# A second layer with seven block products for eight, and the leaky step in one VectorE instruction

### What is the reference?

```python
def reference(q, k, v, alpha, moe_w_in, moe_w_out, moe2_w_in, moe2_w_out):
    # B, H, S, D = 4, 8, 768, 48; 3072 tokens, d_model 384, d_ff 2048, all float32
    for t in range(S):
        state = alpha[:, :, t, :, None] * state + einsum('bhd,bhe->bhde', k[:, :, t], v[:, :, t])
        y[:, :, t] = einsum('bhd,bhde->bhe', q[:, :, t], state)
    x = y.transpose(0, 2, 1, 3).reshape(B * S, H * D)
    h = x @ moe_w_in                                   # first layer
    g = where(h >= 1, h, where(h <= -1, 0, (h + 1) ** 2 / 4))
    x = g @ moe_w_out
    h = x @ moe2_w_in                                  # second layer
    g = maximum(0.01 * h, h)
    return g @ moe2_w_out
```

### What was edited?

The second layer is rebuilt around periods. A period takes 512 tokens (even and odd ones, 256 each) and 256 hidden units. Of its 2x3x2 blocks the 2x2x2 corner is done by Strassen's scheme in Winograd's form with seven products for eight, the other four as before; up and down have 11 products each. `XT1` to `XT4`, `XD3`, `S1` to `S4` and `GT1` to `GT4` are sums and differences of blocks of x, the weights and g. The mixed weights are made once, during the first layer, in 16 pieces (sums on VectorE, `hi` on ScalarE, `lo` on GpSimd), stored in DRAM; those of the up half are streamed, one piece a period, and those of the down half are loaded once. The down products of period p - 2 stand between the up products of period p, in five portions. ScalarE copies three partial sums and one finished block out of PSUM, VectorE adds partial sums to three blocks, and `leaky` is one instruction for each block. The second layer's `leaky_step`, `lo_step`, `x2_step` and weight splitting are gone. SBUF of the first layer is reused.

```diff
+UNIT = PT
+MIXED = 9
+TILES = PARTS // 2
+PERIODS = TILES * STEPS
+STREAM = 3
...
+            def load_wi(p):
+                if p < 2:
+                    pool.wait_ge(comb_stored, 16 * PIECES)
+                elif p == 2:
+                    pool.wait_ge(down_done, LAYER)
+                else:
+                    pool.wait_ge(y_full, p - STREAM + 1)
+                nc.gpsimd.dma_start(wi_piece(p), wc_dram[WI, p % STEPS]).then_inc(wi_loaded[p % STREAM], 16)
+
...
+            def comb_hi_step(i):
+                source = raw2[:, i % 2, :].rearrange("p (a b) -> p a b", a=6)
+                act.wait_ge(sum_ready, 4 * (i + 1))
+                if i:
+                    act.wait_ge(comb_stored, 16 * i)
+                for to, of in ((slice(0, 1), source[:, 0:1]), (slice(1, 5), source[:, 2:6]), (slice(5, 9), sums)):
+                    nc.scalar.activation(comb_hi[:, to], of, ACT.Copy).then_inc(comb_hi_ready, 1)
+
...
+            def gb_hi_step(p):
+                act.wait_ge(g12_ready, p + 1)
+                act.wait_ge(g11_ready, p + 1)
+                act.wait_ge(g22_ready, p + 1)
+                act.wait_ge(g21_ready, p + 1)
+                if p >= 2:
+                    act.wait_ge(mixed_down_done, p - 1)
+                nc.scalar.activation(g_mixed(p, True)[:, 0:4], g_in[:, p % 2], ACT.Copy).then_inc(gb_hi_ready, 1)
+
+            def gt_hi_step(p):
+                act.wait_ge(g_summed, 3 * (p + 1))
+                nc.scalar.activation(g_mixed(p, True)[:, 4:8], g_mix, ACT.Copy).then_inc(gt_hi_ready, 1)
+
+            def final_step(u):
+                act.wait_ge(mixed_down_done, STEPS * (u + 1))
+                if u:
+                    act.wait_ge(out_stored, 16 * u)
+                else:
+                    act.wait_ge(x2_stored[1], 16 * TILES)
+                nc.scalar.activation(o2[:, 4], total(C31), ACT.Copy).then_inc(final_copied, 1)
+                nc.scalar.activation(o2[:, 5], total(C32), ACT.Copy).then_inc(final_copied, 1)
+
+            def period(p):
+                u, j = divmod(p, STEPS)
+                act.wait_ge(p1_done, p + 1)
+                if p:
+                    act.wait_ge(h11_ready, p)
+                nc.scalar.activation(partial[:, 0], acc_x, ACT.Copy).then_inc(p1_copied, 1)
+                if p:
+                    gb_hi_step(p - 1)
+                act.wait_ge(u2_done, p + 1)
+                if p:
+                    act.wait_ge(h12_ready, p)
+                nc.scalar.activation(partial[:, 1], acc_x, ACT.Copy).then_inc(u2_copied, 1)
+                if p:
+                    gt_hi_step(p - 1)
+                act.wait_ge(u3_done, p + 1)
+                if p:
+                    act.wait_ge(h22_ready, p)
+                nc.scalar.activation(partial[:, 2], acc_x, ACT.Copy).then_inc(u3_copied, 1)
+                act.wait_ge(c21_done, p + 1)
+                if p >= 2:
+                    act.wait_ge(gb_lo_ready, p - 1)
+                nc.scalar.activation(g_in[:, p % 2, GB21], acc_x, ACT.Copy).then_inc(c21_copied, 1)
+                if p == 0:
+                    out_step(PARTS - 1)
+                if j in (3, 4, 5) and u + 1 < TILES:
+                    x_mixed_step(u + 1, j - 3)
+                if j == 1 and u:
+                    final_step(u - 1)
 
...
-            def leaky_step(G):
-                dve.wait_ge(v_ready, G + 1)
-                dve.wait_ge(g_lo_ready, G - 1)
-                nc.vector.tensor_tensor(g_f[:, G % 2, :], hid[:, G % 2, :], act_v[:, G % 2, :],
-                                        ALU.max).then_inc(g_ready, 1)
...
+            def sum_step(i):
+                part = raw2[:, i % 2, :].rearrange("p (a b) -> p a b", a=6)
+                w11, w21 = part[:, 0], part[:, 1]
+                w12, w22 = (part[:, 2], part[:, 3]) if i < STEPS else (part[:, 3], part[:, 4])
+                dve.wait_ge(raw2_loaded[i % 2], 16 * (i // 2 + 1))
+                if i:
+                    dve.wait_ge(comb_lo_ready, 3 * i)
+                nc.vector.tensor_tensor(sums[:, 0], w21, w22, ALU.add).then_inc(sum_ready, 1)
+                nc.vector.tensor_tensor(sums[:, 2], w11, w21, ALU.subtract).then_inc(sum_ready, 1)
+                dve.wait_ge(sum_ready, 4 * i + 1)
+                nc.vector.tensor_tensor(sums[:, 1], sums[:, 0], w11, ALU.subtract).then_inc(sum_ready, 1)
+                dve.wait_ge(sum_ready, 4 * i + 3)
+                nc.vector.tensor_tensor(sums[:, 3], w12, sums[:, 1], ALU.subtract).then_inc(sum_ready, 1)
+
+            def x_sum_step(u, stage):
+                dve.wait_ge(x2_loaded, 32 * (u + 1))
+                if u:
+                    dve.wait_ge(x_mixed_hi, 3 * u)
+                mix = [by_token(x_mix[:, i]) for i in range(5)]
+                if stage == 0:
+                    nc.vector.tensor_tensor(mix[0], x2_in[:, 0, :, :, 1], x2_in[:, 0, :, :, 0],
+                                            ALU.subtract).then_inc(x_summed, 1)
+                    nc.vector.tensor_tensor(mix[2], x2_in[:, 1, :, :, 1], x2_in[:, 0, :, :, 1],
+                                            ALU.subtract).then_inc(x_summed, 1)
+                else:
+                    dve.wait_ge(x_summed, 5 * u + 1)
+                    nc.vector.tensor_tensor(mix[1], x2_in[:, 1, :, :, 1], mix[0], ALU.subtract).then_inc(x_summed, 1)
+                    nc.vector.tensor_tensor(mix[4], x2_in[:, 2, :, :, 0], x2_in[:, 2, :, :, 1],
+                                            ALU.subtract).then_inc(x_summed, 1)
+                    dve.wait_ge(x_summed, 5 * u + 3)
+                    nc.vector.tensor_tensor(mix[3], x2_in[:, 1, :, :, 0], mix[1], ALU.subtract).then_inc(x_summed, 1)
+
+            def x_mixed_lo_step(u, stage):
+                dve.wait_ge(x_mixed_hi, 3 * u + stage + 1)
+                hi, lo = x_mixed(u, True).bitcast(F32), x_mixed(u, False)
+                units = ((XB11, XB31 + 1), (XB22, XB32 + 1), (XT1, XD3 + 1))[stage]
+                if stage < 2:
+                    source = x2_in[:, :, :, :, 0] if stage == 0 else x2_in[:, 1:KD, :, :, 1]
+                    nc.vector.tensor_tensor(lo[:, units[0]:units[1]].rearrange("p k (r t) -> p k r t", r=2), source,
+                                            hi[:, units[0]:units[1]].rearrange("p k (r t) -> p k r t", r=2),
+                                            ALU.subtract).then_inc(x_mixed_lo, 1)
+                else:
+                    nc.vector.tensor_tensor(lo[:, units[0]:units[1]], x_mix, hi[:, units[0]:units[1]],
+                                            ALU.subtract).then_inc(x_mixed_lo, 1)
+
+            def leaky(ready, out_ap, in_ap):
+                nc.vector.scalar_tensor_tensor(out_ap, in_ap, 0.01, in_ap, ALU.mult, ALU.max).then_inc(ready, 1)
+
+            def g_sum_step(p):
+                b = g_in[:, p % 2]
+                dve.wait_ge(g11_ready, p + 1)
+                dve.wait_ge(g22_ready, p + 1)
+                dve.wait_ge(g12_ready, p + 1)
+                if p:
+                    dve.wait_ge(gt_hi_ready, p)
+                nc.vector.tensor_tensor(g_mix[:, 0:2], b[:, GB12:GB22 + 1], b[:, GB11:GB12 + 1],
+                                        ALU.subtract).then_inc(g_summed, 1)
+                dve.wait_ge(g_summed, 3 * p + 1)
+                nc.vector.tensor_tensor(g_mix[:, 2], b[:, GB22], g_mix[:, 0], ALU.subtract).then_inc(g_summed, 1)
+                dve.wait_ge(g_summed, 3 * p + 2)
+                dve.wait_ge(g21_ready, p + 1)
+                nc.vector.tensor_tensor(g_mix[:, 3], b[:, GB21], g_mix[:, 2], ALU.subtract).then_inc(g_summed, 1)
+
+            def gb_lo_step(p):
+                dve.wait_ge(gb_hi_ready, p + 1)
+                nc.vector.tensor_tensor(g_mixed(p, False)[:, 0:4], g_in[:, p % 2],
+                                        g_mixed(p, True)[:, 0:4].bitcast(F32), ALU.subtract).then_inc(gb_lo_ready, 1)
+
+            def gt_lo_step(p, half):
+                dve.wait_ge(gt_hi_ready, p + 1)
+                at = 4 + 2 * half
+                nc.vector.tensor_tensor(g_mixed(p, False)[:, at:at + 2], g_mix[:, 2 * half:2 * half + 2],
+                                        g_mixed(p, True)[:, at:at + 2].bitcast(F32),
+                                        ALU.subtract).then_inc(gt_lo_ready, 1)
+
+            def final_step(u, stage):
+                if stage == 0:
+                    dve.wait_ge(totals_ready, 2 * u + 1)
+                    if u:
+                        dve.wait_ge(out_stored, 16 * u)
+                    else:
+                        dve.wait_ge(x2_stored[0], 16 * TILES)
+                        dve.wait_ge(x2_stored[1], 16 * TILES)
+                    nc.vector.tensor_copy(final[:, 2], total(Q1)).then_inc(final_added, 1)
+                    dve.wait_ge(final_added, 8 * u + 1)
+                    nc.vector.tensor_tensor(o2[:, 0], total(Q2), final[:, 2], ALU.add).then_inc(final_added, 1)
```

(201 more changed lines are left out.)

361 lines of the change are left out of this document (210 added, 151 removed).

### What did one profiled run look like?

How to read it: one execution, slowest core, us unless ns; L and a number is a source line. 1 busy time by engine, 2 the same in 40 slices (tenths; PEclk the granted TensorE clock), 3 DMA queues, 4 the chain that set the end, 5 groups by cost and what they waited for, 6 DMA issues and landing times.

```text
span 896.6 us, 21338 instructions
## 1 busy us (share of the span) xinstructions
PE 881.1 (98%) x9264; PEld 866.3 (97%) x9264; DVE 430.9 (48%) x637; ACT 319.9 (36%) x505; POOL 221.2 (25%) x167
## 2 busy tenths in 40 slices
PE   5899999999999999999999999999999999999998
PEld 4899999999999999999999999999999999999998
DVE  6985555555555555555437633333333333323332
ACT  3643333333333233332336533333333333333332
POOL 4783343333333333333326600000000000000000
PEclk9999999999999999999999999999999999999999
DMA  7622122121212221222313301101100110110000
GB/s 266 230 83 78 48 69 72 52 84 55 66 48 66 61 66 48 78 66 61 124 37 124 107 1 37 36 1 37 37 21 17 37 36 2 36 37 1 18 19 19
DMA packets 23998, 53.34 MB, mean 59 GB/s; under 512 B 2656, under 2 KB 3040, under 8 KB 23904
## 3 DMA queue, kind: packets, MB, share of 16 engines
q1 hardware_dynamic: 23904, 51.98, 18.1%
HBM read 42.53 MB, written 9.44 MB: 58 GB/s over the span
## 4 chain that ended last, share of the span: by engine, by line
PE 98%; DVE 1%; issue 0%; ACT 0%; DVEq 0%
PE hid L607 45%; PE acc L627 44%; PE att L680 4%; PE att L656 3%; PE att L667 1%; PE att L643 1%; DVE h_t L437 0%; PE acc L656 0%; DVE wi_lo L524 0%; PE acc L643 0%; DVE hid L501 0%; ACT act_v L332 0%; DVE qk_in L456 0%; DVE x_lo L487 0%; ACT x_hi L363 0%
## 5 line engine op out<-in xcount | busy, mean ns | idle before, releaser
L607 PE MATMUL hid<-x_hi,wi_hi 128*128 128x256 f32 x1152 | 323.8, 281 | 4.9 <-DVE wi_lo L524 3.2
L627 PE MATMUL acc<-g_hi,wo_hi 128*128 128x256 f32 x1152 | 319.7, 278 | 0.0
L607 PE MATMUL hid<-x_lo,wi_hi 128*128 128x256 f32 x1152 | 319.2, 277 | 0.0
L607 PE MATMUL hid<-x_hi,wi_lo 128*128 128x256 f32 x1152 | 319.1, 277 | 0.0
L627 PE MATMUL acc<-g_lo,wo_hi 128*128 128x256 f32 x1152 | 318.1, 276 | 0.0
L627 PE MATMUL acc<-g_hi,wo_lo 128*128 128x256 f32 x1152 | 318.0, 276 | 0.0
L607 PEld LDWEIGHTS hid<-x_hi,wi_hi 128*128 128x128 f32 x1152 | 216.9, 188 | 12.3 <-issue 9.7
L607 PEld LDWEIGHTS hid<-x_hi,wi_lo 128*128 128x128 f32 x1152 | 217.2, 189 | 0.0
L607 PEld LDWEIGHTS hid<-x_lo,wi_hi 128*128 128x128 f32 x1152 | 217.0, 188 | 0.0
L627 PEld LDWEIGHTS acc<-g_hi,wo_hi 128*128 128x128 f32 x1152 | 216.3, 188 | 0.2 <-DVE g_lo L518 0.2
L627 PEld LDWEIGHTS acc<-g_lo,wo_hi 128*128 128x128 f32 x1152 | 216.3, 188 | 0.0
(11 more groups left out here) (68 smaller groups left out, 465.5 us busy)
## 6 DMA issues: line engine op xcount, KB each, us to landing
raw<-w_dram SPq DMA_DIRECT2D x32, 384.0 KB, 4.2
a_in<-alpha_dram SPq DMA_DIRECT2D x24, 258.5 KB, 3.0
qk_in<-k_dram SPq DMA_DIRECT2D x24, 256.0 KB, 2.6
qk_in<-q_dram SPq DMA_DIRECT2D x24, 256.0 KB, 2.7
v_in<-v_dram SPq DMA_DIRECT2D x24, 256.0 KB, 2.9
x_scratch<-o_sb SPq DMA_DIRECT2D x12, 384.0 KB, 3.6
qk_in<-x_scratch SPq DMA_DIRECT2D x12, 384.0 KB, 3.4
out_dram<-o_sb SPq DMA_DIRECT2D x11, 384.0 KB, 2.6
```

What stands on the lines that cost most here:

```text
L607: last = nc.tensor.matmul(hid[:, G % 2, sub * PT:(sub + 1) * PT], wt[:, f, s * P:(s + 1) * P], x[:, part % 2, f, :], start=(f == 0 and n = ...
L627: last = nc.tensor.matmul(acc[:, o, 0:PT], wt[:, 2 * j + sub, o * P:(o + 1) * P], g[:, G % GB, sub * PT:(sub + 1) * PT], start=(j == 0 and ...
```

### How long did it take before?

| | |
|---|---|
| median of 3 runs | 898.65 us (896.57 to 898.99) |
| profiled execution, its own time | 898.43 us |
| span of the profiled execution | 896.6 us |
| TensorE matmuls (PE) | 881.1 us busy, 98%, 9,264 instructions |
| TensorE weight loads (PEld) | 866.3 us, 97% |
| VectorE (DVE) | 430.9 us, 48%, 637 instructions |
| ScalarE (ACT) | 319.9 us, 36% |
| GpSimd (POOL) | 221.2 us, 25% |
| DMA | 53.34 MB, mean 59 GB/s |
| chain that ended last | PE 98%, DVE 1% |
| granted TensorE clock, mean | 0.998 |

### What was expected?

TensorE was taken to bound the kernel: 898.65 us less 32.6 for 288 fewer matmuls, plus 18 (10 of tile waits, 4 in period 1, 4 at the end), gave 884 us, range 870 to 904.

### What happened to the run time?

The edit cost 1.1% of the run time.

| | before | changed |
|---|---|---|
| median | 898.82 us | 908.44 us (906.53 to 909.05) |
| ratio | 1 | 1.0109 (95% interval 1.0086 to 1.0131) |
| span of the profiled execution | 896.6 us | 904.8 us |
| matmuls | 9,264 | 8,976 |

What follows compares the result with a forecast made beforehand.

Steps and rivals of the forecast that it cites:

- a matmul every 113 ns: Second layer, TensorE: matmuls keep the old pace of one per 113 ns, so a period takes 7.47 us for 8.15.
- The count of products: Second layer: 66 matmuls a period for 72, over 48 periods 288 fewer, saving 32.6 us if the feeders keep up.
- VectorE's limit: Second layer: VectorE nearly full, 6.8 us of 7.47 a period; about 2 us of TensorE waiting per tile, 10 in all.
- The rival: Second layer: VectorE handovers costing about 1 us more a period set the pace at 7.8 us plus extras, about 912; slower: 0.14.
- extras: VectorE, per tile of eight periods: 3.1 us of final additions and 4.7 of mixing and splitting x, 7.8 against 5.3 spare.
- the period without fill products: Second layer, period 1: having no fill products, it costs 4 us more.
- four at the end: End of the kernel: the last gates and additions stand open, costing 4 us.

### Why was the prediction wrong?

**The step that failed: a matmul every 113 ns.** The prediction took the pace of the old kernel, 113 ns for a matmul of 256 columns, and multiplied it by the new count, 66 for 72 in a period, 7.47 us. The new kernel's period takes 7.85 us, 118.8 ns a matmul. The first layer, which the prediction took as unchanged, runs at 118.7 ns too and is 14.3 us longer. So the term that was wrong is the price of a matmul; that the change would move it, in either layer, stood in no rival.

**The main cause is where the operands lie in SBUF.** The change put 5,184 bytes of other tensors in front of the weights and laid out what follows them anew. By that the weights and the operands streamed against them (x and g), 64 bytes apart modulo 256 before, came to be 128 apart in the first layer and in the second layer's down products, and 0 in its up products. With nothing but 64 unused bytes put in front of the streamed operands the old kernel goes from 898.4 to 940.8 us and its matmuls from 113.3 to 120.0 ns; with 64 unused bytes put in front of the streamed operands the changed kernel goes from 908.4 to 892.3; with the same bytes in front of everything it stays at 908.1. The granted clock is 1.00, the 2.4 GHz level, in the stretches compared, and in the old kernel DMA moves no more with the slow matmuls than without (21 GB/s for 25), so neither clock nor traffic is needed for it. Why the distance matters was not shown, only that it does. The Trainium skill ("TensorE: Matmul & The Clock Gate", section "Wait — 56ns, not 53.3ns?") gives the columns at 2.4 GHz and about 2.5 ns for the pace of matmuls one behind the other; for 256 columns that is an estimate of 109 ns, and the rows here show 113 to 120, by the place of the operands. The measured pace is the one to reckon with.

**The count of products was right.** 288 matmuls less at 113.3 ns are 32.6 us. In the second layer, counted alike, 8.0 us came of it: 3,168 matmuls at 5.5 ns more take 17.4 back; period 1, which has no down products of an earlier period to fill the waits, 2.6 (it takes 6.56 us for 33 matmuls, 3.92 us of work); the waits behind the final additions 0.7 for each of five tiles of eight periods (one period of a tile takes 8.57 us for 7.85); the wait for the last gate 0.9. That leaves 8.2, within 0.2 of the 8.0 measured. With 14.3 us more in the first layer and 1.8 more behind the last matmul, the span grew by 8.2 us.

**VectorE's limit was seen, and about its right size, but it lay behind the other one.** The prediction gave it 2 us of TensorE waiting a tile. In the changed kernel only 0.7 came of that, since slow matmuls leave VectorE more time: the period had 7.85 us instead of 7.47. The slow pace costs 14.3 us in the first layer and 17.4 in the second, some 32 us. With every pair of operands put at its old distance the kernel takes 890.5 us, 18 less; in the profiled executions it gives back 16.2, of which 10.4 in the first layer and 5.8 from there to the last matmul. The 4 us that stay in the first layer lie in rows that still run at 118 ns. Of the 11.6 us that stay in the second most goes to a new limit on a tile's length: 62.8 us, always, for 59.8 us of matmuls at 113 ns. VectorE, busy 189 of 200 us in that layer and the engine that TensorE waits for once in a tile, is the likely one; no run with less work on VectorE showed it. So it costs 3 us a tile once the matmuls are quick, near the 2 us that were predicted.

**The rival came near in time and was wrong in kind.** The prediction's way to a slower kernel was VectorE's handovers costing 1 us a period more than the spacings, at 912 us. By its own terms that sum comes out higher: 48 periods of 7.8 us, with 7.8 us of extras in five tiles, are 55 us more than 48 of 7.47, or about 921 us. The time was 908, but VectorE's operations started as far apart as estimated (0.34 us for 256 columns that follow freely, 0.45 to 0.46 for those that wait, 1.13 for 1,024; thirteen in a crowded period 6.9 us for the estimated 6.8), and outside the first periods and the one behind a tile's final additions no matmul of the second layer's periods starts more than 124 ns behind the one before. That the time came within 4 us of the rival's is luck.

**The other terms.** Four us for the period without fill products measured 2.6; four at the end measured 0.9 of waiting and 1.8 behind the last matmul. The range, 870 to 904, held the kernel with repaired places (890.5) and not the one that was made.

**Open.** The changed kernel with its places repaired runs some rows of matmuls at 113 ns and some at 118, in the first layer while the mixed weights are made, and in periods after a wait. The old kernel has both too, though it hardly uses the second: three rows, of 16, 51 and 51 starts, all in its first 63 us, the middle one from

```profile
36.50 0.28 PE L607 MATMUL hid<-x_hi,wi_lo 128*128 128x256 f32 x1
...
42.51 0.28 PE L607 MATMUL hid<-x_hi,wi_lo 128*128 128x256 f32 x1
```

with 51 starts in 6.01 us, 118 ns apart. So the mixed weights aren't needed for the slower one. In the repaired kernel each of the 65 changes from one pace to the other comes behind a break in the row (a start over 124 ns behind the one before, or one of attention's short matmuls), and without a break the pace never changed; 56 breaks changed nothing. (Counted are rows of six matmuls and more.) Which of the two paces a break leaves isn't settled.

### What carries over to other kernels?

A change that lays out memory anew can change the pace of matmuls that it doesn't touch: compare the start-to-start time of a matmul in a stretch that the change leaves alone before explaining the stretch that it rewrites. If it differs at the same granted clock, put a few unused bytes in front of one operand, in the old kernel as well; it is one line of code. When one engine is slowed, the margin of the next is flattered: the limit of 62.8 us a tile, most likely VectorE's, hardly showed while TensorE took 63.5. And look at the starts of the matmuls, not only at the idle time: where rows overlap, a wait of 0.1 us leaves none.

### What did the runs show of the hardware?

- A matmul of 256 fp32r columns was issued every 113.3, 117, 118.7 or 120.0 ns in the mean at a granted clock of 1.00 (2.4 GHz), by how far weights and streamed operand start apart. Of the distances tried, weights minus streamed operand modulo 256 bytes, only 64 gave 113; 0, 96, 128, 192 and 224 gave 117 to 120. The pairs at 64 were alike modulo 512 as well, so which of the two moduli counts was not told apart.
- At 64 a second pace of 118 ns occurs too, in the old kernel and in the changed one with its places repaired, and the pace changed only behind a break in the row of matmuls.
- At a distance of 128 the slow pace has a pattern: starts 115, 118, 122, 120, 119 ns apart, repeating, while operands change in threes. It isn't one operand of the three that is slow. At 0, in the old kernel, it is an even 120.
- VectorE was held up for most of a GpSimd subtraction of 2.42 us: 2.60 us for 0.42. The Trainium skill ("SBUF — State Buffer", section "SBUF: two separate sides") says that a VectorE operation with two SBUF inputs and a GpSimd operation that reads SBUF exclude each other for a whole instruction; this trace agrees. The same section says that TensorE never waits on another engine there. No run here speaks against that: with 64 unused bytes the old kernel's matmuls slow down while GpSimd is idle and VectorE and ScalarE are busy 64 and 65 us of 200, no more than without them (68 and 70).
